# Separate stacking buffers for queries and keys, an in-place division, and a later last spreading

## What was changed

Queries and keys are no longer mixed in one input: `qs` and `ks` hold them apart. The inverse is multiplied into their divided halves in place, by two instructions of half the width, and `kin` is gone. The products by P are written to `Ku` and `Qu`, which have one buffer each, and are stacked to `Kt` and `Qt` (two buffers each) by four DMAs for the keys and four for the queries, each of half the former size. Each stacking has its own waits and its own semaphores. At the start, the last of the eight spreadings stands behind the first stackings.

```diff
-            def stack(i):
+            def stack_q(i):
                 u = i % 2
-                sp.wait_ge(s_uu, i + 1)
-                sp.wait_ge(s_ou, i + 1)
+                sp.wait_ge(s_qu, i + 1)
                 if i >= 2:
-                    sp.wait_ge(s_tr, updates(i - 2))
                     sp.wait_ge(s_sc, i - 1)
                     if carries(i - 2):
                         sp.wait_ge(s_cr, carries(i - 2))
                 for h in range(2):
                     for s in range(2):
-                        sp.dma_start(QKt[lanes(s, i), u, h].rearrange("p c b t -> p (c b t)"),
-                                     QKu[lanes(h, i), u, s].rearrange("p a x t -> p (a x t)")).then_inc(s_qk[u], 16)
+                        sp.dma_start(Qt[lanes(s, i), u, h].rearrange("p c t -> p (c t)"), Qu[lanes(h, i), s, :]
+                                     ).then_inc(s_qr[u], 16)
+
+            def stack_k(i):
+                u = i % 2
+                sp.wait_ge(s_ku, i + 1)
+                if i >= 2:
+                    sp.wait_ge(s_tr, updates(i - 2))
+                    sp.wait_ge(s_sc, i - 1)
+                for h in range(2):
+                    for s in range(2):
+                        sp.dma_start(Kt[lanes(s, i), u, h].rearrange("p c t -> p (c t)"), Ku[lanes(h, i), s, :]
+                                     ).then_inc(s_kr[u], 16)
...
             sp.wait_ge(s_a2, 3)
-            for b in range(L // SPREAD):
+            for b in range(L // SPREAD - 1):
                 spread(b)
-            load_under(2)
-            load_over(2)
-            stack(0)
+            stack_q(0)
+            load_q(2)
+            stack_k(0)
+            load_k(2)
+            spread(L // SPREAD - 1)
...
-                load_under(3)
-                load_over(3)
-                stack(1)
+                stack_q(1)
+                load_q(3)
+                stack_k(1)
+                load_k(3)
                 for i in range(NT):
                     if i + VB - 1 < NT:
                         load_v(i + VB - 1)
+                    if i + 2 < NT:
+                        stack_k(i + 2)
                     if i + 4 < NT:
-                        load_over(i + 4)
+                        load_k(i + 4)
                     if i >= 1:
                         store(i - 1)
                     if i + 2 < NT:
-                        stack(i + 2)
+                        stack_q(i + 2)
                     if i + 4 < NT:
-                        load_under(i + 4)
+                        load_q(i + 4)
...
             def divided(i):
                 u = i % 2
                 dve.wait_ge(s_inv, i + 1)
-                dve.wait_ge(s_ov[u], 16 * (i // 2 + 1))
+                dve.wait_ge(s_k[u], 16 * (i // 2 + 1))
+                dve.wait_ge(s_q[u], 16 * (i // 2 + 1))
+                for h, x in enumerate((qs, ks)):
+                    part = x[:, u, :].rearrange("p (c h t) -> p c h t", c=PAIRS, h=2)[:, :, h]
+                    dve.scalar_tensor_tensor(out=part, in0=inv[:, :].rearrange("p (c h t) -> p c h t", c=PAIRS, h=2)[:, :, h],
+                                             scalar=-1.0, in1=part, op0=ALU.mult, op1=ALU.mult).then_inc(s_kin, 1)
+
+            def keys(i):
+                dve.wait_ge(s_kin, 2 * i + 2)
                 if i >= 1:
-                    dve.wait_ge(s_ou, i)
-                dve.scalar_tensor_tensor(out=kin[:, :], in0=inv[:, :], scalar=-1.0, in1=ovs[:, u, :],
-                                         op0=ALU.mult, op1=ALU.mult).then_inc(s_kin, 1)
+                    dve.wait_ge(s_kr[(i - 1) % 2], 64 * ((i - 1) // 2 + 1))
+                dve.tensor_tensor(Ku[:, :, :], Pc[:, i % 3], bc(ks[:, i % 2, :], 1, 2), ALU.mult).then_inc(s_ku, 1)
+
+            def queries(i):
+                u = i % 2
+                dve.wait_ge(s_kin, 2 * i + 1)
+                if i >= 1:
+                    dve.wait_ge(s_qr[(i - 1) % 2], 64 * ((i - 1) // 2 + 1))
+                dve.tensor_tensor(Qu[:, :, :], Pc[:, i % 3], bc(qs[:, u, :], 1, 2), ALU.mult).then_inc(s_qu, 1)
...
                 def turn_waits(i):
-                    pe.wait_ge(s_qk[i % 2], 64 * (i // 2 + 1))
+                    pe.wait_ge(s_kr[i % 2], 64 * (i // 2 + 1))
                     if i >= 1:
                         pe.wait_ge(s_kT, updates(i - 1))
...
                 def scores(i):
                     u = i % 2
-                    pe.wait_ge(s_qk[u], 64 * (i // 2 + 1))
+                    pe.wait_ge(s_kr[u], 64 * (i // 2 + 1))
+                    pe.wait_ge(s_qr[u], 64 * (i // 2 + 1))
```

More of the change, by code:

```diff
@@ L69, in bc, with build @@
     return a.to_broadcast(shape)
-def build(nc, decay, wide, over, under, v, q, k, v_seq, w_skip, w_gate, w1, w2, w_in, w_out, y):
+def build(nc, decay, wide, qh, kh, vh, q, k, v, w_skip, w_gate, w1, w2, w_in, w_out, y):
     ctx = ExitStack()
@@ L124, in build @@
             err = alloc(two, "err", [P, W])
-            kin = alloc(two, "kin", [P, W])
-            QKu = alloc(two, "QKu", [P, 2, 2, 2 * PAIRS, 2, L])
-            QKt = alloc(two, "QKt", [P, 2, 2, PAIRS, 4, L])
+            p2 = alloc(two, "p2", [P, W])
             em = alloc(two, "em", [P, 2, 2, DC])
             eb = alloc(two, "eb", [P, 2, DC])
+            Ku = alloc(two, "Ku", [P, 2, W])
+            Qu = alloc(two, "Qu", [P, 2, W])
+            Kt = alloc(two, "Kt", [P, 2, 2, PAIRS, C])
+            Qt = alloc(two, "Qt", [P, 2, 2, PAIRS, C])
             KT = alloc(two, "KT", [P, 2 * PAIRS, P])
@@ L135, in build @@
             parts = alloc(two, "parts", [P, NT, PAIRS, NG])
-            uns = alloc(two, "uns", [P, 2, W])
-            ovs = alloc(two, "ovs", [P, 2, W])
+            qs = alloc(two, "qs", [P, 2, W])
+            ks = alloc(two, "ks", [P, 2, W])
             vs = alloc(two, "vs", [P, VB, PAIRS, 2, HALF])
@@ L141, in build @@
             psq = alloc(two, "psq", [P, 2, W])
-            p2 = alloc(two, "p2", [P, W])
             St = alloc(two, "St", [P, 2, 2, PAIRS, HALF])
@@ L283, in build @@
         s_zg = sem("s_zg")
-        s_un = [sem(f"s_un{u}") for u in range(2)]
-        s_ov = [sem(f"s_ov{u}") for u in range(2)]
+        s_q = [sem(f"s_q{u}") for u in range(2)]
+        s_k = [sem(f"s_k{u}") for u in range(2)]
         s_v = [sem(f"s_v{u}") for u in range(VB)]
@@ L295, in build @@
         s_kin = sem("s_kin")
-        s_ou = sem("s_ou")
-        s_uu = sem("s_uu")
+        s_ku = sem("s_ku")
         s_em = sem("s_em")
-        s_qk = [sem(f"s_qk{u}") for u in range(2)]
+        s_qu = sem("s_qu")
+        s_kr = [sem(f"s_kr{u}") for u in range(2)]
+        s_qr = [sem(f"s_qr{u}") for u in range(2)]
         s_tr = sem("s_tr")
@@ L329, in pview @@
             return x[:, :, t0:t1, 0:2, n * PAIRS:(n + 1) * PAIRS].rearrange("p h t s c -> p s c h t")
[L331 to L338, removed]
         s_rc = sem("s_rc")
@@ L497, in _, with load_q, load_k @@
                 load_decay(b)
-            def load_under(i):
+            def load_q(i):
                 if i >= 2:
-                    sp.wait_ge(s_uu, i - 1)
-                sp.dma_start(uns[:, i % 2, :], under[i]).then_inc(s_un[i % 2], 16)
-            def load_over(i):
+                    sp.wait_ge(s_qu, i - 1)
+                sp.dma_start(qs[:, i % 2, :], qh[i]).then_inc(s_q[i % 2], 16)
+            def load_k(i):
                 if i >= 2:
-                    sp.wait_ge(s_kin, i - 1)
-                sp.dma_start(ovs[:, i % 2, :], over[i]).then_inc(s_ov[i % 2], 16)
+                    sp.wait_ge(s_ku, i - 1)
+                sp.dma_start(ks[:, i % 2, :], kh[i]).then_inc(s_k[i % 2], 16)
             def load_v(i):
@@ L511, in load_v @@
                     sp.wait_ge(s_yy, i - VB + 1)
-                sp.dma_start(vs[:, i % VB].rearrange("p c h e -> p (c h e)"), v[i]).then_inc(s_v[i % VB], 16)
+                sp.dma_start(vs[:, i % VB].rearrange("p c h e -> p (c h e)"), vh[i]).then_inc(s_v[i % VB], 16)
             def lanes(h, i):
                 return half(h) if i < 2 else slice(HALF * h, HALF * h + D)
-            def stack(i):
+            def stack_q(i):
                 u = i % 2
-                sp.wait_ge(s_uu, i + 1)
-                sp.wait_ge(s_ou, i + 1)
+                sp.wait_ge(s_qu, i + 1)
                 if i >= 2:
-                    sp.wait_ge(s_tr, updates(i - 2))
                     sp.wait_ge(s_sc, i - 1)
@@ L540, in _ @@
             for n in range(2):
-                load_over(n)
-                load_under(n)
+                load_k(n)
+                load_q(n)
             for n in range(VB - 1):
@@ L600, in block_ @@
                         for n in range(B):
-                            row = v_seq[bass.ds(c + n * NC, 1), bass.ds(b * SB + j, 1), :].rearrange(
+                            row = v[bass.ds(c + n * NC, 1), bass.ds(b * SB + j, 1), :].rearrange(
                                 "o r (j h e) -> (o r) j h e", j=PAIRS, h=2)[:, :, :, 0:D]
@@ L610, in block_ @@
```

(52 more changed lines are left out.)

## What the kernel has to compute

```python
scale = np.minimum(mag, 0.999) / (mag + 1e-06)
a_re_n, a_im_n = (a_re * scale, a_im * scale)
for t in range(S):
    ar, ai = (a_re_n[:, :, t, :, None], a_im_n[:, :, t, :, None])
    new_re = ar * S_re - ai * S_im
    new_im = ar * S_im + ai * S_re
    kv = np.einsum('bhd,bhe->bhde', k[:, :, t], v[:, :, t])
    S_re, S_im = (new_re + kv, new_im)
    y[:, :, t] = np.einsum('bhd,bhde->bhe', q[:, :, t], S_re)
```

## Where the time went without the edit

| what | value |
|---|---|
| profiled execution, its time | 1015.23 us |
| its span on the core | 1013.5 us |
| busy over the span: PE, DVE, ACT | 824.6, 627.4, 478.4 us |
| start of the scores of chunk 1 | 169.18 us |
| start of the scores of chunk 23, the last | 398.70 us |
| DVE busy, 180 to 380 us (sum of its windows) | 149.5 of 200 us |
| DMA share, 240 to 280 and 280 to 320 us | 0.72, 0.69 |
| GB/s, 240 to 280 and 280 to 320 us | 196, 191 |
| granted PE clock, the same two windows | 0.96, 0.87 |

### One profiled run, no edit

One profiled execution on the slowest core, in us unless ns is written; L12 is line 12 of the kernel. 1 busy time (PEld: TensorE's weight loads), 2 busy tenths in 40 slices (PEclk: granted clock), 3 DMA queues, 4 the chain that ended last, 5 costly groups with the idle time before them and its releaser, 6 DMA issues.

```text
span 1013.5 us, 15070 instructions
## 1 busy us (share of the span) xinstructions
PE 824.6 (81%) x5092; PEld 749.4 (74%) x5092; DVE 627.4 (62%) x1122; ACT 478.4 (47%) x804; POOL 93.4 (9%) x135
## 2 busy tenths in 40 slices
PE   2455305778868789299999959999999999999998
PEld 1233205767768678289999949999989999999997
DVE  5999997767878685777878754443343333433433
ACT  7877755456655652645656523333333233333221
POOL 4000022000000000133434320000000000000000
PEclk9656657889988799579999979999999999999999
DMA  8711116767776665847576530010010100000000
GB/s 247 227 22 14 23 23 171 189 180 193 199 194 192 182 192 183 316 145 287 198 279 223 194 125 1 1 63 1 1 62 0 39 23 0 32 1 1 32 1 32
DMA packets 80562, 113.67 MB, mean 112 GB/s; under 512 B 33249, under 2 KB 56033, under 8 KB 80129
## 3 DMA queue, kind: packets, MB, share of 16 engines
q1 hardware_dynamic: 77056, 102.42, 34.0%
q0 software_dynamic: 3456, 10.62, 3.1%
HBM read 73.56 MB, written 17.69 MB: 90 GB/s over the span
## 4 chain that ended last, share of the span: by engine, by line
PE 57%; DVE 2%; DMA 1%; issue 1%; SPq 0%; ACT 0%; DVEq 0%; POOL 0%; ACTq 0%; POOLq 0%
PE psD L1666 8%; PE psD L1665 8%; PE psD L1667 8%; PE psT L1665 5%; PE psT L1667 5%; PE psT L1666 5%; PE psS L1665 5%; PE psS L1666 4%; PE psS L1667 4%; PE psY L1667 1%; PE psY L1665 1%; PE psY L1666 1%; DMA xl<-final 1%; PE psX L1713 1%; PE psY L1659 1%
## 5 line engine op out<-in xcount | busy, mean ns | idle before, releaser
L1479 DVE TENSOR_TENSOR r<-rl 128x512 f32<-128x512 f32 x96 | 66.5, 692 | 158.2 <-ACT rl L1060 158.2
L1060 ACT ACTIVATE rl<-psD 128x512 f32<-128x512 f32 x96 | 57.3, 597 | 199.1 <-PE psD L1667 198.1
L1665 PE MATMUL psD<-xlT_hi,wi_hi 128*128 128x512 f32 x288 | 115.2, 400 | 2.3 <-DMA xl<-final 2.3
L1666 PE MATMUL psD<-xlT_lo,wi_hi 128*128 128x512 f32 x288 | 114.1, 396 | 0.0
L1667 PE MATMUL psD<-xlT_hi,wi_lo 128*128 128x512 f32 x288 | 113.1, 393 | 0.0
L1206 DVE TENSOR_TENSOR h_lo<-r,h_hi 128x512 fp32r<-128x512 f32 x96 | 66.5, 692 | 65.9 <-ACT h_hi L1063 65.9
L1063 ACT CAST h_hi<-r 128x512 fp32r<-128x512 f32 x96 | 59.6, 621 | 72.7 <-DVE r L1479 72.7
L1530 PE MATMUL psT<-ident,QKt 128*128 128x128 f32 x160 | 29.0, 340 | 59.1 <-DMA QKt<-QKu 59.1
L1530 PEld LDWEIGHTS psT<-ident,QKt 128*128 128x128 f32 x160 | 22.9, 174 | 62.7 <-DMA QKt<-QKu 47.8
L1665 PE MATMUL psT<-wo_hi,h_hi 128*128 128x384 f32 x192 | 64.9, 338 | 0.0
L1666 PE MATMUL psT<-wo_lo,h_hi 128*128 128x384 f32 x192 | 64.9, 338 | 0.0
(11 more groups left out here) (226 smaller groups left out, 2060.9 us busy)
## 6 DMA issues: line engine op xcount, KB each, us to landing
QKt<-QKu SPq DMA_DIRECT2D x88, 192.0 KB, 3.7
w1r<-in_moe_w SPq DMA_DIRECT2D x9, 1536.0 KB, 6.4
w2r<-in_moe_w SPq DMA_DIRECT2D x8, 1536.0 KB, 7.7
A<-in_decay SPq DMA_DIRECT2D x16, 576.0 KB, 4.8
ovs<-in_over SPq DMA_DIRECT2D x24, 256.0 KB, 4.0
uns<-in_under SPq DMA_DIRECT2D x24, 256.0 KB, 4.1
vs<-in_v SPq DMA_DIRECT2D x24, 256.0 KB, 4.3
rows<-xs SPq DMA_DIRECT2D x24, 192.0 KB, 3.5
```

Of the source, the lines that this page charges most:

```text
L1060: nc.scalar.activation(rl[:, :], bank[4 + n % 2], ACT.Relu).then_inc(s_rl, 1)
L1479: dve.tensor_tensor(r2[:, n % 2, :], rl[:, :], rl[:, :], ALU.mult).then_inc(s_r2, 1)
L1665: pe.matmul(out, left[0], right[0], start=first, stop=False)
L1666: pe.matmul(out, left[0], right[1], start=False, stop=False)
```

## A guess before measuring

The prediction took the attention chunks to be bound by waits around one joint transfer of keys and queries. A 26 us gain over 22 chunks, less a 4 to 5 us later start, gave about -21 us: 993 us, between 979 and 1010.

## Measured

Change in run time: -3.0%.

The kernel takes 983.51 us (median of 4 runs, 982.77 to 985.26) against 1014.26 us before: ratio 0.9702, 95% interval 0.9685 to 0.9719. The profiled execution has a span of 981.8 us, 31.7 us less than before.

A forecast was written before the change was run, and what follows sets the result against it.

The forecast's parts named there:

- where it acts and which waits end: Attention chunks, no engine full: waits around the stacking cost PE 43.1 us and VectorE 35.6 us; the change cuts them.
- the ring said to set the period: Attention chunks: stacking waits for carried matmuls two chunks back, these for turnings, those for the stacking before; 10.8 us a turn.
- VectorE becomes the limit: Attention chunks after the change: VectorE sets the pace, busy about 7.8 us a chunk plus some 0.15 us for split divisions.
- 9.2 us a chunk: Attention chunks: forecast period after the change, from 10.4 us before; a gain of 1.2 us x 22 = 26 us.
- the late start: Kernel start: the last spreading, 7.76 us of issue, moves between first and second stacking; the second slips about 4 to 5 us.
- The way to the other side: SyncE's queue: half-sized issues still take 0.8 us, chunks keep 10.4 us, time about 1018 us; chance of slower 0.12.

## Looking back

### Why the prediction was right in its range and half right in its ring

**The main cause.** Before, TensorE's turnings of the keys stood behind one transfer that brought keys and queries together, which could leave only when both products were made. That closed a way through two chunks: mask, rotation, both products, a 192 KB stacking (3.2 us of issue, 3.7 us to landing), turnings, carried part, output, scores, mask; 20.5 us in the trace of before (270.05 to 290.57), at a mean of 10.26 us a chunk. After, the turnings wait for the keys alone, and these leave before the queries are multiplied; a chunk takes 8.52 us. With one line put back, the turnings waiting for the queries as well, the new kernel takes 1018.8 us instead of 983.5 and 10.28 us a chunk. So nothing else in the change brings a net gain without it.

**Right: where it acts and which waits end.** The prediction said that the attention chunks were bound by a wait for the stacking, and that the turnings' wait (43.1 us from 180 to 380 us) and VectorE's behind ScalarE's squares (35.6 us) would go. They fell to 3.7 and 1.2 us.

**Half right: the ring said to set the period.** The prediction had one ring: a stacking's "four issues wait until the queries' last reader two chunks earlier, the carried matmuls, has ended", these stand behind the next turnings, and those wait for the stacking before, 10.8 us a turn. The turnings' wait for the whole stacking does belong to what bound the kernel. The wait for the carried matmuls alone doesn't set the period. From 180 to 380 us nine of 19 stackings left right behind the carried matmuls (as at 287.72 us), but ten right behind the products (as at 277.00 us), and a turn of 10.8 us is longer than the 10.26 us of a chunk. With a third buffer for the stacked halves, and so without that wait, the old kernel takes 1020.0 us, no less than before (1014.4), since the way over the products binds by itself. With the carried wait put back for the keys, the new kernel takes 984.9 us, within the scatter of 983.5. The forecast held all the same because the change opens both ways at once: the turnings' freedom from the queries, which the prediction names beside the buffer's wait, is a step of both.

**Partly right: "VectorE becomes the limit".** It is busy 173.3 of 200 us against 149.5, so it is the fullest engine, but not full. Between the masks of chunks 2 and 20 (VectorE masks the scores once a chunk) it is busy 7.9 us a chunk (142.0 of 155.5 us), which is the size that the prediction gave it. TensorE still waits 20.7 us ahead of the scores, and VectorE 10.0 us for the queries' transfer out of their one buffer. From 180 to 380 us the queries' stackings left within 0.13 us behind the issue ahead of them in SyncE's queue, and 1.0 to 3.6 us behind their product: the order of that queue is part of the new limit.

**A size off: 9.2 us a chunk.** It measured 8.52. The prediction counted 10.4 us before, from scores to scores, and a gain of 26 us; from mask to mask it was 10.26 us, and the gain 38.3 us. One term it left out is TensorE's clock. After TensorE had stood idle for 5.87 us ahead of the turnings, the granted clock was 0.50, the lower of its two levels, and the eight turnings took 1.97 us; after 0.60 us idle it was 1.00, and they took 1.09 us. The mean granted clock from 180 to 380 us rose from 0.88 to 0.99, and TensorE's busy time between the masks of chunks 2 and 20, for the same work, fell from 148.7 to 132.6 us, 0.9 us a chunk. The work behind the wait lies on the same way, so a shorter wait also made that work shorter; how much of the 0.9 us lies on that way isn't measured. The Trainium skill, "TensorE: Matmul & The Clock Gate", Part 1: The HAM clock gate, has the array's clock either at 1.2 or at 2.4 GHz, by how busy it was recently; the trace agrees, with a granted clock of 1.00 from 265 to 287 us after and of 0.50 from 283.70 to 285.70 us before, and turnings that are 1.8 times as long at the lower level.

**Right in kind, the slip too small: the late start.** The prediction had the last spreading, moved between the first and second stacking, delay the second by 4 to 5 us. The second stacking slipped by 8.7 us (158.21 to 166.89), the second turnings by 8.1 us and the mask of chunk 1 by 6.4 us. With the spreading back in its place and all else new, the second stacking starts at 161.51 us and the kernel takes 979.0 us. So the move makes 5.4 us of the slip and costs some 4.5 us of the total, and brings nothing, because the first stacking waited for its product until 151.5 us either way. The other 3.3 us of the slip the prediction left out: with one buffer for the unstacked keys, their product for chunk 1 waits for the transfer of chunk 0.

**The way to the other side didn't come.** The prediction's strongest reason for no gain was SyncE's queue filling up, if each half-sized issue still took the 0.8 us of a whole one. Four of them take 2.4 us, 0.6 each, where four whole ones took 3.2; eight cost 1.6 us more of the queue a chunk, and the chunk became shorter all the same.

Together: 38.3 us gained in 22 chunks less 6.4 us at the start are 31.9 us, against the 21 us forecast (26 less 5).

### What to carry to other kernels

Where one transfer brings two things to an engine that needs only the first for its next step, part them, make the first early, and let each reader wait for its own part. When two ways round a loop have nearly the same length, take each wait away on its own before one is called the cause: here the wait for a free buffer looked like the ring, and removing it alone gained nothing. With parted transfers in one in-order queue, the order of the queue and single buffers can become the next ring (with the keys' stacking held until the queries' product was made, the new kernel took 1023.4 us), so check what each issue stands in front of, at the start as well.

### What the runs showed of the hardware

- Halving a stacking DMA (64 or 48 partitions, 4 KB to 2 KB each) took its issue from 0.8 to 0.6 us and its median landing from 3.7 to 2.6 us: far from half, so two halves cost more of the queue (4.8 against 3.2 us a chunk) than one whole.
- The DMA queues moved 231 GB/s at a share of 0.76 from 180 to 380 us, where they had moved 190 GB/s at 0.70: a share of 0.7 was not a limit, and the landing of the 256 KB loads became shorter (3.2 us against 4.0 and 4.1).
- Waits are served where the DMA is issued, and one holds up what stands behind it. In the run that held the keys' stacking until the queries' product was made (at 295.64 us), SyncE's queue issued nothing from 293.31 to 295.70 us, though the load of keys that stands next behind that stacking waits only for the keys' product, made at 290.99; it was issued at 298.64. Issue time adds to it: the queries' four issues followed at 300.30 us, with the queue issuing nearly without a break from 295.70. The Trainium skill, "DMA: Bandwidth & Descriptors", Anatomy of one DMA — SWDGE (gpsimd) path, says that the DMA engines don't wait on semaphores and that such waits happen on the issuing sequencer; the 2.4 us without an issue fit that.
